# Routing ranks from per-partition counts, fp32r row lists, re-ordered first products of the experts, and constant products on TensorE in the last stage

### What is the reference?

```python
q_assign = argmax(q_n @ c_n.T); k_assign = argmax(k_n @ c_n.T)      # B, H, S, D = 2, 8, 768, 64; 16 clusters
scores = where(q_assign == k_assign, scale * q @ k.T, -1e9)
x = softmax(scores) @ v                                              # -> 1536 x 512

noisy = x @ w_gate + log1p(exp(x @ w_noise)) * noise                 # 8 experts
top2, top2_w = the two largest of noisy, softmax over the two
for e in range(8):                                                   # w1[e] 512x1024, w2[e] 1024x512
    out[mask] += top2_w * (relu(x[mask] @ w1[e]) @ w2[e])

logits = x @ phi                                                     # 32 slots, 4 of each expert
slot_in = softmax(logits, over rows).T @ x
slot_out[e] = relu(slot_in[e] @ v1[e]) @ v2[e]                       # again 8 experts, 2 MB per matrix
result = softmax(logits, over slots) @ slot_out
```

### Which lines change?

1. The last attention group makes its product with v by tiles of 128 queries, at steps 94, 96 and 98, into another PSUM bank, where before all 384 queries were made at steps 98 and 101.
2. Routing sums each partition's picks first and multiplies those sums (128x8) by the constant matrices, while the scan along the 12 tokens goes on; the rank is then a sum of three parts.
3. The one-hot matrices of the row lists are fp32r. The lists of weights still multiply in fp32.
4. In the experts stage, 12 of the 24 products for the weights stay ahead of the transposes, 8 go between the transposes and 4 behind them.
5. In the soft mixture, TensorE multiplies two constants (128x128 by 128x256, fp32) into a bank that nobody reads: 7 products ahead of the wait for the seventh matrix, 1 ahead of the eighth, 3 ahead of its second half, 1 ahead of the output tiles.

The diff, without the definitions of buffers:

```diff
+    LAST_PV_AT = [STEPS - 2 + 2 * tile for tile in range(HALF)]
+        def pv_of(group):
+            return (psum[:, 6, :], prep)[group == GROUPS - 1][:, 0:HALF * P]
...
-                    if group >= 0 and group < 2 * s.UNITS:
+                    if group >= 0 and group < GROUPS - 1:
...
+                if step in LAST_PV_AT:
+                    group, tile = GROUPS - 1, LAST_PV_AT.index(step)
+                    cols = slice(tile * P, (tile + 1) * P)
+                    pe.wait_ge(copied_a, group * GS + 2 * tile + 2)
+                    pe.wait_ge(copied_b, group * GS + 2 * tile + 2)
+                    if tile == 0:
+                        pe.wait_ge(x_done, group - 1)
+                    par = group // 2 % 2
+                    for c in range(T):
+                        for h in range(2):
+                            last = nc.tensor.matmul(pv_of(group)[h * D:(h + 1) * D, cols], v_raw[par][:, h, c, :], p_t[group % 2][:, c, h, cols],
+                                                    start=(c == 0), stop=(c == T - 1), tile_position=(0, h * D))
+                    if tile == HALF - 1:
+                        last.then_inc(pv_done, 1)
...
             pe.wait_ge(run_ready, 1)
-            flat = lambda y: y.rearrange("p t e -> p (t e)")
-            nc.tensor.matmul(flat(ranks), k["before"][:, :], flat(chosen), start=True, stop=False)
-            nc.tensor.matmul(flat(ranks), k["ones"][:, :], flat(run[2][:, 7:7 + NT, :]), start=False, stop=True)
-            nc.tensor.matmul(totals, k["ones"][:, :], run[2][:, 7 + NT, :], start=True, stop=True).then_inc(ranks_done, 1)
+            nc.tensor.matmul(totals, k["ones"][:, :], picked[:, :], start=True, stop=True)
+            nc.tensor.matmul(above, k["before"][:, :], picked[:, :], start=True, stop=True).then_inc(ranks_done, 1)
...
             step(v.tensor_tensor(chosen, oh[:, 0, :, :], oh[:, 1, :, :], ALU.add))
+            v.tensor_reduce(picked[:, :], chosen.rearrange("p t e -> p e t"), AX.X, ALU.add).then_inc(run_ready, 1)
             for j in range(4):
                 a, b = run[(0, 1, 2, 1)[j]], run[(1, 2, 1, 2)[j]]
-                ins = v.tensor_tensor(b[:, 8:, :], a[:, 8:, :], a[:, 8 - 2 ** j:8 + NT - 2 ** j, :], ALU.add)
-                if j < 3:
-                    step(ins)
-            ins.then_inc(run_ready, 1)
-
-            dve.wait_ge(exp_ready, 1)
-            step(v.tensor_scalar(tot[:, :], expo[:, :], 1.0, 1e-9, ALU.add, ALU.add))
-            step(v.reciprocal(value[:, 1, 0, :], tot[:, :]))
-            step(v.tensor_tensor(value[:, 1, 1, :], value[:, 1, 0, :], expo[:, :], ALU.mult))
+                step(v.tensor_tensor(b[:, 8:, :], a[:, 8:, :], a[:, 8 - 2 ** j:8 + NT - 2 ** j, :], ALU.add))
+
             dve.wait_ge(ranks_done, 1)
-            step(v.tensor_copy(rank[:, :, :], ranks))
-            step(v.tensor_copy(n_e[:, :], totals))
...
-            step(v.scalar_tensor_tensor(rank[:, :, :], row3(offs[:, :]), float(s.CHUNK), rank[:, :, :], ALU.mult, ALU.add))
+            step(v.scalar_tensor_tensor(base[:, :], offs[:, :], float(s.CHUNK), above, ALU.mult, ALU.add))
+            step(v.tensor_tensor(rank[:, :, :], run[2][:, 7:7 + NT, :], row3(base[:, :]), ALU.add))
...
+            dve.wait_ge(exp_ready, 1)
+            step(v.tensor_scalar(tot[:, :], expo[:, :], 1.0, 1e-9, ALU.add, ALU.add))
+            step(v.reciprocal(value[:, 1, 0, :], tot[:, :]))
+            step(v.tensor_tensor(value[:, 1, 1, :], value[:, 1, 0, :], expo[:, :], ALU.mult))
             dve.wait_ge(lists_done, 1)
...
+        WEIGHTS_TO = (PAIRS // 2, PAIRS // 2 + 4, PAIRS - 4, PAIRS - 4)
...
-            for m in range(PAIRS):
-                if m % NT == 0:
-                    pe.wait_ge(right_ok, m // NT + 1)
-                last = nc.tensor.matmul(weights_ps, left[:, m, :], col_hot[:, m, :], start=(m == 0), stop=(m == PAIRS - 1))
-            last.then_inc(weights_done, 1)
+            def weigh_lists(first, end):
+                for m in range(first, end):
+                    if m % NT == 0:
+                        pe.wait_ge(right_ok, m // NT + 1)
+                    last = nc.tensor.matmul(weights_ps, left[:, m, :].bitcast(F32), col_hot[:, m, :], start=(m == 0), stop=(m == PAIRS - 1))
+                    if m == PAIRS - 1:
+                        last.then_inc(weights_done, 1)
+
+            done = 0
             for t in range(TT):
+                weigh_lists(done, WEIGHTS_TO[t])
+                done = WEIGHTS_TO[t]
                 pe.wait_ge(gathered[t], 16)
...
+            weigh_lists(done, PAIRS)
...
+            for c in range(KC):
+                turn_lo(0, c, x_first[c])
             dve.wait_ge(weights_done, 1)
             nc.vector.tensor_copy(list_weights[0:TL, :], weights_ps)
-            for c in range(KC):
-                turn_lo(0, c, x_first[c])
...
+            def keep_warm(count):
+
+                for _ in range(count):
+                    nc.tensor.matmul(psum[:, 0, 0:2 * P], k["ident"][:, :], k["zeros"][:, 0:2 * P], start=True, stop=True)
+
             for e in range(E):
+                if e >= E - 2:
+                    keep_warm((7, 1)[e - (E - 2)])
                 pe.wait_ge(w2_loaded[e], 16)
                 pe.wait_ge(ht_ready, e + 1)
...
                     if e == E - 1 and f == Q:
+                        keep_warm(3)
                         pe.wait_ge(w2_rest, 16)
...
             pe.wait_ge(comb_lo_ok, G)
+            keep_warm(1)
             pe.wait_ge(ys_hi_ok, 1)
...
+        for name, wide, dt in (("list_left", s.TILE, F32R), ("list_right", s.COLS, F32R), ("list_hot", s.COLS, F32)):
+            views.append(self.nc.alloc_sbuf_tensor_at(name, [P, pairs, wide], dt, offset=self.early_at + at * 4))
```

More of the change, by code:

```diff
@@ L205, in attention, with back_of @@
         pt_a, pt_b = psum[:, 4, 0:HALF * P], psum[:, 5, 0:HALF * P]
-        pv = psum[:, 6, 0:HALF * P]
         prep = psum[:, 7, :]
-        back = prep[:, 0:HALF * P]
-        gate_ps = prep[:, HALF * P:HALF * P + GS * GE].rearrange("p (x e) -> p x e", e=GE)
+        GROUPS = 2 * s.UNITS
+        def pv_of(group):
+            return (psum[:, 6, :], prep)[group == GROUPS - 1][:, 0:HALF * P]
+        def back_of(group):
+            bank = (prep, psum[:, 6, :])[group >= GROUPS - 2]
+            return bank[:, 0:HALF * P], bank[:, HALF * P:HALF * P + GS * GE].rearrange("p (x e) -> p x e", e=GE)
         def prep_bank(unit, slot):
@@ L367, in _ @@
                         act.wait_ge(back_done, step // GS - 2)
-                    nc.scalar.activation(out_t[:, :], pv, ACT.Copy).then_inc(out_copied, 1)
+                    nc.scalar.activation(out_t[:, :], pv_of(step // GS - 2), ACT.Copy).then_inc(out_copied, 1)
                 for u, slot in slots_at(step):
@@ L464, in _ @@
                     dve.wait_ge(back_done, group + 1)
+                    back, gate_ps = back_of(group)
                     t0 = group % 2 * HALF
@@ L574, in _ @@
                             for h in range(2):
-                                last = nc.tensor.matmul(pv[h * D:(h + 1) * D, :], v_raw[par][:, h, c, :], p_t[group % 2][:, c, h, :],
+                                last = nc.tensor.matmul(pv_of(group)[h * D:(h + 1) * D, :], v_raw[par][:, h, c, :], p_t[group % 2][:, c, h, :],
                                                         start=(c == 0), stop=(c == T - 1), tile_position=(0, h * D))
@@ L627, in routing @@
         chosen = run[0][:, 8:, :]
+        picked = sb("picked", [P, E])
+        base = sb("base", [P, E])
         rank = sb("rank", [P, NT, E])
@@ L634, in routing @@
         left, right, col_hot, value = shared.list_parts()
-        n_e = sb("n_e", [P, E])
         ccmp = sb("ccmp", [P, E, s.STEPS + 1])
@@ L640, in routing @@
         psum = ctx.enter_context(nc.psum_tensor("psum_b", [P, 8, 512], F32))
-        ranks = psum[:, 6, 0:NT * E].rearrange("p (t e) -> p t e", t=NT)
+        above = psum[:, 6, 0:E]
         totals = psum[:, 7, 0:E]
@@ L717, in _ @@
             step(v.tensor_tensor(chosen, oh[:, 0, :, :], oh[:, 1, :, :], ALU.add))
+            v.tensor_reduce(picked[:, :], chosen.rearrange("p t e -> p e t"), AX.X, ALU.add).then_inc(run_ready, 1)
             for j in range(4):
                 a, b = run[(0, 1, 2, 1)[j]], run[(1, 2, 1, 2)[j]]
-                ins = v.tensor_tensor(b[:, 8:, :], a[:, 8:, :], a[:, 8 - 2 ** j:8 + NT - 2 ** j, :], ALU.add)
-                if j < 3:
-                    step(ins)
-            ins.then_inc(run_ready, 1)
-            dve.wait_ge(exp_ready, 1)
-            step(v.tensor_scalar(tot[:, :], expo[:, :], 1.0, 1e-9, ALU.add, ALU.add))
-            step(v.reciprocal(value[:, 1, 0, :], tot[:, :]))
-            step(v.tensor_tensor(value[:, 1, 1, :], value[:, 1, 0, :], expo[:, :], ALU.mult))
+                step(v.tensor_tensor(b[:, 8:, :], a[:, 8:, :], a[:, 8 - 2 ** j:8 + NT - 2 ** j, :], ALU.add))
             dve.wait_ge(ranks_done, 1)
-            step(v.tensor_copy(rank[:, :, :], ranks))
```

(13 more changed lines are left out.)

### Where does the old version spend its time?

How to read it: one execution, slowest core, us unless ns; L and a number is a source line. 1 busy time by engine, 2 the same in 40 slices (tenths; PEclk the granted TensorE clock), 3 DMA queues, 4 the chain that set the end, 5 groups by cost and what they waited for, 6 DMA issues and landing times.

```text
span 734.8 us, 11144 instructions
## 1 busy us (share of the span) xinstructions
PE 666.5 (91%) x4092; PEld 555.1 (76%) x4092; DVE 380.4 (52%) x626; ACT 330.9 (45%) x598; POOL 231.5 (32%) x305
## 2 busy tenths in 40 slices
PE   4899999999999994599999999999999999948986
PEld 2676777667676762599999999999999999734334
DVE  4676676858677784743534344444435352114222
ACT  5675767666675773112534443433444252112002
POOL 8856446281725000051050505041321505210000
PEclk9999999999999998559999999999999999977998
DMA  8910220303020000037190918264462959759994
GB/s 205 380 23 24 64 72 16 87 1 87 23 65 31 13 22 23 0 79 259 33 290 0 295 29 246 77 201 123 156 166 107 267 218 284 252 184 400 381 371 175
DMA packets 71299, 105.24 MB, mean 143 GB/s; under 512 B 31000, under 2 KB 39192, under 8 KB 70864
## 3 DMA queue, kind: packets, MB, share of 16 engines
q1 hardware_dynamic: 62496, 86.17, 34.8%
q0 software_dynamic: 8752, 18.38, 10.5%
HBM read 87.54 MB, written 16.99 MB: 142 GB/s over the span
## 4 chain that ended last, share of the span: by engine, by line
PE 51%; DMA 3%; DVE 1%; SPq 1%; issue 1%; ACT 0%; DVEq 0%; POOLq 0%; ACTq 0%
PE psum_c L899 12%; PE psum_c L901 12%; PE psum_c L900 12%; DMA w_plain<-in_moe_w 2%; PE psum_d L1260 2%; PE psum_c L921 2%; PE psum_c L894 1%; PE psum_c L945 1%; PE psum_d L1208 1%; PE psum_c L933 1%; PE psum_c L935 1%; PE psum_c L934 1%; SPq L1187 1%; DMA x<-y_sums 1%; DMA y_sums<-y_rows,give 1%
## 5 line engine op out<-in xcount | busy, mean ns | idle before, releaser
L877 POOL DMA_INDIRECT y_sums<-y_rows,give x32 | 52.0, 1625 | 203.9 <-ACT y_rows L982 189.1
L450 DVE TENSOR_REDUCE row_max<-psum_a 128x1 f32<-128x768 f32 x96 | 91.6, 955 | 42.9 <-PE psum_a L549 42.5
L362 ACT ACTIVATE probs<-psum_a,row_max 128x768 f32<-128x768 f32 x96 | 86.6, 902 | 35.9 <-DVE row_max L450 34.8
L899 PE MATMUL psum_c<-x_hi,w_parts 128*128 128x416 f32 x256 | 91.4, 357 | 0.9 <-DVE x_lo L1025 0.7
L901 PE MATMUL psum_c<-x_lo,w_parts 128*128 128x416 f32 x256 | 90.5, 353 | 0.0
L900 PE MATMUL psum_c<-x_hi,w_parts 128*128 128x416 f32 x256 | 90.3, 353 | 0.0
L1041 DVE SCALAR_TENSOR_TENSOR h_lo<-psum_c,h_hi 128x416 fp32r<-128x416 f32 x64 | 37.8, 591 | 95.9 <-ACT h_hi L992 95.9
L1517 DVE TENSOR_TENSOR w_parts<-w_plain,w_parts 128x2048 fp32r<-128x2048 f32 x30 | 68.6, 2290 | 32.6 <-ACT w_parts L1495 32.6
L559 PE MATMUL psum_a<-ident,probs 128*128 128x128 f32 x576 | 81.2, 274 | 2.7 <-DVE p_t L454 2.3
L992 ACT ACTIVATE h_hi<-psum_c 128x416 fp32r<-128x416 f32 x64 | 33.2, 518 | 104.0 <-PE psum_c L901 104.0
L899 PE MATMUL psum_c<-h_hi,w_parts 128*128 128x416 f32 x224 | 79.9, 357 | 0.0
(11 more groups left out here) (234 smaller groups left out, 1066.4 us busy)
## 6 DMA issues: line engine op xcount, KB each, us to landing
w_plain<-in_moe_w SPq DMA_DIRECT2D x34, 1024.0 KB, 12.4
w_plain<-in_moe_w SPq DMA_DIRECT2D x12, 2048.0 KB, 13.2
soft_extra<-in_moe_w SPq DMA_DIRECT2D x2, 2048.0 KB, 23.9
y_sums<-zeros POOLq DMA_DIRECT2D x13, 256.0 KB, 10.1
early_room<-in_q SPq DMA_DIRECT2D x16, 192.0 KB, 4.1
early_room<-in_k SPq DMA_DIRECT2D x16, 192.0 KB, 4.0
early_room<-in_v SPq DMA_DIRECT2D x16, 192.0 KB, 2.5
x_rows<-x_all SPq DMA_DIRECT2D x8, 384.0 KB, 3.5
```

Source lines behind the costliest of these rows:

```text
L362: nc.scalar.activation(probs[step % RING][:, :, :], sc[step % 2], ACT.Exp, bias=row_max[:, step % 4:step % 4 + 1], accum_out=den[:, step % ...
L450: nc.vector.tensor_reduce(row_max[:, step % 4:step % 4 + 1], sc[step % 2], AX.XY, ALU.max, negate=True).then_inc(max_done, 1)
L877: nc.gpsimd.indirect_dma_start(out=dram["y"], out_offset=bass.IndirectOffsetOnAxis(ap=give[:, t:t + 1], axis=0), in_=y_rows[:, t, :], in_o ...
L899: nc.tensor.matmul(out, hi, a_hi, start=first, stop=False)
```

### How long did it take before?

| what | us |
|---|---|
| median of 3 executions (range) | 739.46 (736.71 to 739.62) |
| the profiled execution, its own time / span | 736.52 / 734.8 |
| TensorE busy | 666.5 |
| VectorE copies of ranks (L730) and totals (L731) | 0.26 and 0.17, from 297.27; the comparison L734 starts at 297.76 |
| first expert product (L899) | starts at about 326.4 |
| last part of the last matrix: product starts | 718.47 |
| first store of the output is issued | 724.20 |
| 727 to 730 us: DMA busy share, rate | 0.96, 389 GB/s |
| 720 to 722, 722 to 724, 724 to 727 us: granted TensorE clock | 0.60, 0.54, 1.00 |

### What was expected?

Between 287 and 326 us one serial chain (VectorE's routing, row-list products, gather, first transposes) was taken as the bound; 1.4 + 2.3 + 1.4 - 0.3 + 0.75 = 5.5 us off 739.46 gave 734.0 us, range 731.0 to 737.5.

### Faster or slower?

Change in run time: -0.48%.

The changed kernel takes 735.08 us (median of 6, 732.83 to 735.73), the kernel before beside it 738.19 us (median of 6, 736.71 to 739.62). The ratio is 0.9952 (95% interval 0.9937 to 0.9968), so the change saves about 738.19 x 0.0048 = 3.5 us, between 2.4 and 4.7.

A forecast was written before the change was run, and what follows sets the result against it.

The forecast's parts named there:

- Ranks: Routing: products wait for one reduction of about 0.25 us, not the 1.14 us scan, two copies go; 1.4 us saved.
- fp32r row lists: Row lists: 48 instructions of 8.58 us become 24; of VectorE's 3.0 us wait, about 2.3 us saved.
- Weights behind the transposes: Before the experts: four of the 24 weights products ahead of the transposes move behind them; 1.4 us saved.
- The attention tail: Attention's end: 72 narrower instructions take perhaps 5 us against 4.09 for 24, two thirds earlier; about 0.3 us lost.
- The end: Output: constants may keep the clock up, saving 1.6 us, but finish the last matrix about 0.85 later; net 0.75 saved.
- The case against: Narrow products delay attention 3 us, clock rises later in first expert chunk, constants delay the end: about 741; slower 0.07.

### Why was the prediction right, and where its sum was off?

Forecast were 734.0 us, 5.5 us less than the 739.46 known then, with 731.0 to 737.5 as range and 0.66 for faster by over 0.5%. Measured were 735.08 us and a ratio of 0.9952 (0.9937 to 0.9968), about 3.5 us saved. The direction and the mechanism held; the size lies a third under the forecast and just on the wrong side of 0.5%, and the term for the end, where the constants are, had the wrong sign. (738.19 us was the median of the kernel before when it was measured beside the change.)

The main cause of the outcome is the serial chain between attention and the experts. In the profiles it is 5.0 us shorter from the start of routing to the first expert product (37.47 us before, 32.48 after), and TensorE is the bound of the experts behind it, whose stretch was 327.91 and 327.88 us. Undone one by one, its parts raised the time by 1.4, 1.2 and 0.6 us, and the attention tail by 0.5, each uncertain by 1.7 us or more. Surer is the whole front (these three parts and the attention tail) against the old one with equal constant products in the last stage: with twelve it is worth 6.1 us, with five 5.9, with none 4.1, each uncertain by 1.4 to 2.2 us; the stretches of the two profiles add up to 5.4. The twelve constant products alone, on the kernel before, cost 2.6 us, and 6.1 - 2.6 = 3.5 us is what the whole change saved.

- Ranks: 1.4 us forecast, 1.55 in the profiles. Sums of eight numbers per partition, multiplied while the scan goes on, took the scan and two copies off the path; putting the old ranks back brought the stretch from 10.07 to 11.54 us.
- fp32r row lists: 2.3 forecast, 2.29 in the profiles. The products had been slower (8.58 us) than the making of their operands; at half the instructions VectorE is the slower one. Putting fp32 back alone gave the 8.58 us again.
- Weights behind the transposes: 1.4 forecast, 1.15 in the profiles. The last four products (1.52 us) now stand right ahead of the first expert product, which starts behind them without any idle time, so they take back a part of what they gave.
- The attention tail: a loss of 0.3 us was forecast, a gain of 0.40 came. 72 instructions of 128 columns take 3 x 1.53 = 4.59 us and not 5, and the last third, the only one after everything else, is 1.53 us in place of 4.09.
- The end: this is the step that failed. TensorE was to multiply two constants twelve times while it waited for the last matrices, so that its clock stays up for the output; "net 0.75 us saved" rested on a clock that always falls without them (1.6 us lost) and on constants that cost only 0.85. In fact the clock did not always fall: of three profiles without any constants it held in one (last copy 10.85 us behind the last matrix product) and fell in two (12.05 and 12.14 us), and the gain of a held clock is 1.2 us, not 1.6. The constants did hold it, in all eleven profiles that have them. But the cost is larger: with the twelve constants the product with the last matrix came 15.6 to 17.1 us after its load was issued, with few or none at about 14.1 (14.96 in the kernel before). Twelve constants alone made the kernel before slower by 0.35% (0.17 to 0.54%), 2.6 us; taking them out of the change gave 0.9944, not to be told from 0.9952. So the constants as placed are a loss on the kernel before, and at least no measurable gain on the change; with 1, 1, 2 and 1 of them in place of 7, 1, 3 and 1 the changed kernel stands at 0.9916 (0.9890 to 0.9941).
- What the forecast did not have at all: the transfers of the last ten matrices. Their stretch, from the issue of the load of the experts' sums to that of the last half matrix, has a floor of 50.75 us in seven profiles, and up to 3.2 us more when the slow clock lets TensorE free rooms late and the queues run dry. The change's profiled execution had 3.10 of that, the kernel before's none. It also came in one profile with the old front (53.15 us), so the diff is not needed for it, but it hid most of the gain between the two profiles.
- The case against, a time of about 741 us, did not come. Attention's last steps were not delayed by 3 us but ended 0.40 us sooner; in the first expert chunk the products ran at the low clock for 1.9 us (from 321.55 to 323.4 us), against 2.9 before (324.87 to 327.8); only its last part, constants that delay the end, came true.
- The total lies inside the range partly by luck: the front brought about 0.6 us more than the 4.8 forecast for it (5.4 in the profiles), and this covered part of the miss at the end.

The Trainium skill, in "TensorE: Matmul & The Clock Gate", section "What's actually happening", says that the same kernel shows different numbers of slow products from run to run, depending on the gate's phase at the kernel's start. The traces here agree as far as they go: the same output code, with no constants among the last matrices, ran in one kernel with its first products at 0.43 us spacing and in another with none slow. But these two kernels differ in earlier stages, and no run here shows what made the clock fall in one of them.

The Trainium skill, in "SBUF — State Buffer", section "The DMA setup-cost knee", says that every transfer pays a fixed cost of about 2 us, mostly because its semaphore waits for the confirmation of the last byte. The rows agree: in the changed kernel without constants the DMA share was 0.09 from 714 to 716 us, and the last product was released at 716.35.

The best kernel of the study has the change's front, 1, 1, 2 and 1 constants among the last matrices, five in the waits ahead of the dispatch products, and the load of the third second-layer matrix issued earlier: 731.02 us, ratio 0.9902 (0.9878 to 0.9925). Without the earlier load it is 0.9904, and with the 1, 1, 2 and 1 constants alone 0.9916: these three are not told apart by their intervals, so neither the five constants at the dispatch nor the earlier load is shown to be needed.

### What carries over to other kernels?

Filling work must be shorter than the wait it fills, measured in the kernel as it will then be: seven products of 0.47 us stood in a wait that had shrunk to 1.1 us. Where a load waits for a room, the engine that frees the room is on the path even if the queues look full on average; look for dips of the DMA share of a microsecond or two, and ask what released the next load. And before two profiles are compared as wholes, cut both at the same events: here 2.07 us of start and 3.10 us of transfers, neither shown to be the change's, covered a gain of 5.4; pairs of kernels that differ in one group of edits showed it (4.1 to 6.1 us).

### What did the runs show of the hardware?

- A constant fp32 product of 128x128 by 128x256 costs 0.47 us at 2.4 GHz (14 instructions in 3.29 us), and 0.93 at 1.2 GHz (three of them in 2.79 us ahead of the dispatch, granted clock 0.54 there).
- At 1.2 GHz the list products of 128x104 by 128x60 cost 0.36 us in fp32 (24 in 8.58 us) and at most 0.22 in fp32r (12 in 2.67 us, at the pace at which VectorE made their operands).
- The same routing code, in kernels with the same attention, starts at 287.05 to 289.56 us: the first 265 us alone vary by about 2.5 us between executions (265.33 to 267.89), as much as most parts of this change are worth.
- The 12 dispatch products (24 instructions) took 5.35 us with the low clock over all of them, 4.11 to 4.68 with it over a part, 3.18 with most of them at the high clock and 2.78 with all.
- The eight output products or so that run after a fall of the clock at the output come every 0.43 us in place of 0.23, and the last copy comes 1.2 to 1.3 us later (12.05 and 12.14 us behind the last matrix product, against 10.85 to 10.89).
